# x transposed on TensorE again, and only h sent across the partitions by DMA, in the expert loop of an attention and experts kernel

## The diff under test

- Tiles' x is no longer sent across. TensorE transposes x of tile t + 1 between layer 1 of tile t and layer 2 of tile t - 1, in four transposes; ScalarE and VectorE each copy half of the result out of PSUM. GpSimd gathers the next x once TensorE has transposed the last.
- Rows and columns are numbered anew: chunk c of D or FF is every fourth or eighth column from c, and W1 and W2 are loaded in that order (`(p c)` for `(c p)`). So h is written to `shared` in plain order, each quarter of its columns crosses as a plain run, and the turn on VectorE reads it at a stride. The transposes on TensorE read x at a stride of four.
- h crosses in two steps: two DMAs once ScalarE's half of h is saved, two after VectorE's half.
- The second copy of W2 is made half by VectorE and half by ScalarE, each with its own semaphore.

```diff
-    w1_v = w1.rearrange("e (c p) f -> e p c f", p=P)
-    w2_v = w2.rearrange("e (c p) d -> e p c d", p=P)
+    w1_v = w1.rearrange("e (p c) f -> e p c f", p=P)
+    w2_v = w2.rearrange("e (p c) d -> e p c d", p=P)
...
         for t in (1, 2, 3):
-            if t == 1:
-                pool.wait_ge(xT_full, 1)
-            else:
-                pool.wait_ge(x_crossed_in, 16 * PARTS * (t - 1))
+            pool.wait_ge(xT_full, t)
             gather(t)
...
             with pool.If(t + 2 < count):
-                pool.wait_ge(x_crossed_in, 16 * PARTS * (t + 2))
+                pool.wait_ge(xT_full, t + 3)
                 gather(t + 3)
...
-            nc.scalar.activation(h_by_part[:, 0:FC // 2], h_ps[:, 0, :].rearrange("p (c to a) -> p c to a", to=PARTS, a=SUB),
-                                 ACT.Relu).then_inc(h_saved_a, 1)
...
+                act.wait_ge(h_crossed_in, CROSSED * t)
             nc.scalar.activation(h[:, 0:HALF], h_ps[:, 0, :], ACT.Relu).then_inc(h_saved_a, 1)
...
-        def cross_x(t, first=False):
-            act.wait_ge(gathered, 16 * (t + 1))
-            if not first:
-                act.wait_ge(x_turned, t - 1)
-            for to in range(PARTS):
-                act.dma_start(x_crossed[to * SUB:(to + 1) * SUB], x_by_part[:, to]).then_inc(x_crossed_in, 16)
+        def cross_h(t, half, first=False):
+            if half == 0:
+                act.wait_ge(h_saved_a, t + 1)
+                if not first:
+                    act.wait_ge(h_turned, t)
+            else:
+                act.wait_ge(h_saved_b, t + 1)
+            for to in range(half * PARTS // 2, (half + 1) * PARTS // 2):
+                act.dma_start(h_crossed[to * SUB:(to + 1) * SUB], h[:, to * HQ:(to + 1) * HQ]).then_inc(h_crossed_in, 16)
...
         copy_second1(0, first=True)
         save_x(0)
-        cross_x(1, first=True)
         save_h(0, first=True)
+        cross_h(0, 0, first=True)
         copy_second1(1)
-        cross_h(0, first=True)
+        save_x(1)
+        cross_h(0, 1)
+        copy_second2(0, first=True)
         with act.Fori(1, SLOTS) as t:
-            with act.If(t < last):
-                cross_x(t + 1)
+            with act.If(t < prior):
                 save_h(t)
+                cross_h(t, 0)
+                save_x(t + 1)
                 copy_second1(t + 1)
-                cross_h(t)
...
+                cross_h(t, 1)
+                copy_second2(t)
...
+        def every(rows, c, n):
+            return rows.rearrange("p (j c) -> p j c", c=n)[:, :, c]
+
+        def transpose_x(t):
+            pe.wait_ge(gathered, 16 * (t + 1))
             for c in range(DC):
-                last = nc.tensor.transpose(xT_ps[c // 2][:, c % 2 * P:(c % 2 + 1) * P], xg[:, c * P:(c + 1) * P], ident[:])
+                last = nc.tensor.transpose(xT_ps[c // 2][:, c % 2 * P:(c % 2 + 1) * P], every(xg, c, DC), ident[:])
             last.then_inc(xT_full, 1)
...
+        transpose_x(1)
+        layer1(1, now)
+        transpose_x(2)
+        layer2(0, before)
+        with pe.Fori(2, SLOTS) as t:
             with pe.If(t < last):
                 now, before = experts_of(t)
                 layer1(t, now)
+                transpose_x(t + 1)
                 layer2(t - 1, before)
...
-            nc.vector.transpose(hT.rearrange("p c (b of) -> p of (c b)", of=PARTS), h_crossed).then_inc(h_turned, 1)
+            nc.vector.transpose(hT.rearrange("p c (b of) -> p of c b", of=PARTS),
+                                h_crossed.rearrange("p of (a c) -> p of c a", c=FC)).then_inc(h_turned, 1)
...
-            for half in range(halves):
-                cols = slice(half * W2COLS // 2, (half + 1) * W2COLS // 2)
-                last = nc.vector.tensor_copy(second2[:, cols], wbuf[:, bass.ds(weights_at(expert) + W1COLS + cols.start, W2COLS // 2)])
-            last.then_inc(second2_ready, 1)
+            nc.vector.tensor_copy(second2[:, 0:W2COLS // 2], wbuf[:, bass.ds(weights_at(expert) + W1COLS, W2COLS // 2)]).then_inc(second2_ready_a, 1)
...
             with dve.If(t < last):
                 save_h(t)
-                turn_x(t + 1)
+                save_x(t + 1)
                 save_y(t - 1)
                 copy_second2(t)
                 turn_h(t)
```

More of the change, by code:

```diff
@@ L66 @@
 HQ = FF // PARTS
+CROSSED = 16 * PARTS
 EARLY = 2
@@ L1165, in experts @@
     h_crossed = lanes_done[:, 0:FF].rearrange("p (of q) -> p of q", of=PARTS)
-    x_crossed = lanes_done[:, FF:FF + D].rearrange("p (of q) -> p of q", of=PARTS)
-    x_by_part = xg.rearrange("p (c to a) -> p to c a", to=PARTS, a=SUB)
-    h_by_part = h.rearrange("p (to c a) -> p c to a", to=PARTS, a=SUB)
     psum = ctx.enter_context(nc.psum_tensor("psum2", [P, 8, BANK], F32))
@@ L1192, in experts @@
     xT_full, xT_saved_a, xT_saved_b = sem("xT_full"), sem("xT_saved_a"), sem("xT_saved_b")
-    x_crossed_in, x_turned = sem("x_crossed_in"), sem("x_turned")
     h_crossed_in, h_turned = sem("h_crossed_in"), sem("h_turned")
@@ L1200, in experts @@
     early_y_full, early_y_saved, early_out = sem("early_y_full"), sem("early_y_saved"), sem("early_out")
-    second1_ready, second2_ready = sem("second1_ready"), sem("second2_ready")
-    second2_last = sem("second2_last")
+    second1_ready, second2_ready_a, second2_ready_b = sem("second1_ready"), sem("second2_ready_a"), sem("second2_ready_b")
     def weights_at(expert):
@@ L1337, in save_h @@
             if not first:
-                act.wait_ge(h_crossed_in, 16 * PARTS * t)
-            nc.scalar.activation(h_by_part[:, 0:FC // 2], h_ps[:, 0, :].rearrange("p (c to a) -> p c to a", to=PARTS, a=SUB),
-                                 ACT.Relu).then_inc(h_saved_a, 1)
-        def save_last_h(t):
-            act.wait_ge(h_full, 2 * t + 1)
-            act.wait_ge(h_crossed_in, 16 * PARTS * t)
-            nc.scalar.activation(h[:, 0:HALF], h_ps[:, 0, :], ACT.Relu).then_inc(h_saved_a, 1)
-        def cross_h(t, first=False):
-            act.wait_ge(h_saved_a, t + 1)
-            act.wait_ge(h_saved_b, t + 1)
-            if not first:
-                act.wait_ge(h_turned, t)
-            for to in range(PARTS):
-                act.dma_start(h_crossed[to * SUB:(to + 1) * SUB], h[:, to * HQ:(to + 1) * HQ]).then_inc(h_crossed_in, 16)
+                act.wait_ge(h_crossed_in, CROSSED * t)
+            nc.scalar.activation(h[:, 0:HALF], h_ps[:, 0, :], ACT.Relu).then_inc(h_saved_a, 1)
         def save_x(t):
@@ L1380, in copy_second1, with copy_second2 @@
             last.then_inc(second1_ready, 1)
+        def copy_second2(t, first=False):
+            expert = second_of(act, t)
+            act.wait_ge(w_ready, expert + 1)
+            if first:
+                act.wait_ge(early_y_full, EARLY)
+            else:
+                act.wait_ge(y_done, t)
+            nc.scalar.activation(second2[:, W2COLS // 2:W2COLS], wbuf[:, bass.ds(weights_at(expert) + W1COLS + W2COLS // 2, W2COLS // 2)],
+                                 ACT.Copy).then_inc(second2_ready_b, 1)
         act.wait_ge(plan_ready, 1)
-        last = tile_count(act, less=1)
+        prior = tile_count(act, less=2)
         copy_second1(0, first=True)
         save_x(0)
-        cross_x(1, first=True)
         save_h(0, first=True)
+        cross_h(0, 0, first=True)
         copy_second1(1)
-        cross_h(0, first=True)
+        save_x(1)
+        cross_h(0, 1)
+        copy_second2(0, first=True)
         with act.Fori(1, SLOTS) as t:
-            with act.If(t < last):
-                cross_x(t + 1)
+            with act.If(t < prior):
                 save_h(t)
+                cross_h(t, 0)
+                save_x(t + 1)
                 copy_second1(t + 1)
-                cross_h(t)
[L1396 to L1400, removed]
+                cross_h(t, 1)
+                copy_second2(t)
+        last = tile_count(act, less=1)
+        save_h(prior)
+        cross_h(prior, 0)
+        save_x(last)
+        copy_second1(last)
+        cross_h(prior, 1)
+        copy_second2(prior)
+        save_h(last)
+        copy_second2(last)
         save_last_hT()
@@ L1479, in table @@
                 last.then_inc(table_full, 1)
-        def transpose_first_x():
-            pe.wait_ge(gathered, 16)
+        def every(rows, c, n):
+            return rows.rearrange("p (j c) -> p j c", c=n)[:, :, c]
+        def transpose_x(t):
+            pe.wait_ge(gathered, 16 * (t + 1))
             for c in range(DC):
-                last = nc.tensor.transpose(xT_ps[c // 2][:, c % 2 * P:(c % 2 + 1) * P], xg[:, c * P:(c + 1) * P], ident[:])
+                last = nc.tensor.transpose(xT_ps[c // 2][:, c % 2 * P:(c % 2 + 1) * P], every(xg, c, DC), ident[:])
             last.then_inc(xT_full, 1)
@@ L1490, in layer1 @@
                 pe.wait_ge(second1_ready, t + 1)
[L1491 to L1495, removed]
+                pe.wait_ge(xT_saved_a, t + 1)
+                pe.wait_ge(xT_saved_b, t + 1)
+                if not first_tile:
                     pe.wait_ge(h_saved_a, t)
```

(32 more changed lines are left out.)

## What the kernel has to compute

```python
def _attn_ref(q, k, v):                       # 4 x 8 heads, 1152 keys, head_dim 64
    q_pool = q.reshape(B, H, S // 2, 2, D).mean(axis=3)      # 576 queries
    scores = np.matmul(q_pool, k.transpose(0, 1, 3, 2)) / np.sqrt(D)
    attn = np.exp(scores - scores.max(-1, keepdims=True))
    attn = attn / (attn.sum(-1, keepdims=True) + 1e-09)
    return np.matmul(attn, v)

def _moe_ref(x, w_gate, w_local, w1, w2):     # x: 4 x 576 x 512, 8 experts, F = 1024
    logits = x @ w_gate
    local_gate = sigmoid(x @ w_local)
    for b in range(B):
        prev_e = -1
        for s in range(S):
            fresh_e = argmax(logits[b, s])
            e = fresh_e if s == 0 or local_gate[b, s] < 0.5 else prev_e
            prev_e = e
            p = softmax(logits[b, s])
            h = np.maximum(x[b, s] @ w1[e], 0.0)
            out[b, s] = p[e] * (h @ w2[e])
```

## The kernel as it stood

| | us |
|---|---|
| median of 3 runs | 808.53 |
| lowest, highest | 806.65, 810.12 |
| profiled execution, its time and its span | 809.22, 807.4 |
| TensorE matmul busy | 780.7 (97%) |
| VectorE, ScalarE, GpSimd busy | 488.2, 423.0, 362.2 |

### One profiled run, no edit

How to read it: one execution, slowest core, us unless ns; L and a number is a source line. 1 busy time by engine, 2 the same in 40 slices (tenths; PEclk the granted TensorE clock), 3 DMA queues, 4 the chain that set the end, 5 groups by cost and what they waited for, 6 DMA issues and landing times.

```text
span 807.4 us, 14341 instructions
## 1 busy us (share of the span) xinstructions
PE 780.7 (97%) x5115; PEld 508.5 (63%) x5116; DVE 488.2 (60%) x646; ACT 423.0 (52%) x841; POOL 362.2 (45%) x357
## 2 busy tenths in 40 slices
PE   7999999999999999999999999986999999999997
PEld 6787887887877877877878876732323333333333
DVE  5785766765765776866876764813443545455452
ACT  4776766766765765765865863124224232333221
POOL 4975665666666666666666712012122221122121
PEclk9999999999999999999999999997999999999999
DMA  6543243253153152253564002977986889853420
GB/s 236 176 135 94 82 154 97 75 161 98 66 163 103 60 162 78 100 162 96 171 177 123 17 12 57 369 263 168 252 255 149 250 234 268 214 117 86 98 65 21
DMA packets 98246, 114.33 MB, mean 142 GB/s; under 512 B 62398, under 2 KB 71632, under 8 KB 98195
## 3 DMA queue, kind: packets, MB, share of 16 engines
q1 hardware_dynamic: 48643, 88.85, 34.9%
q10 hardware_dynamic: 45984, 14.56, 9.1%
q0 software_dynamic: 3568, 10.23, 4.1%
HBM read 90.78 MB, written 9.99 MB: 125 GB/s over the span
## 4 chain that ended last, share of the span: by engine, by line
PE 89%; DMA 5%; DVE 2%; issue 2%; ACT 1%; ACTq 1%; DVEq 0%; POOL 0%; SPq 0%; POOLq 0%
PE psum L599 16%; PE psum L638 16%; PE psum L669 14%; PE psum L1521 12%; PE psum L1501 12%; PE psum L626 4%; DMA wbuf<-in_w 3%; PE psum L705 2%; PE psum L653 2%; PE psum L687 2%; PE psum L673 2%; PE psum L1422 1%; PE psum L1431 1%; DMA in_lane<-early_x 1%; PE psum L1535 1%
## 5 line engine op out<-in xcount | busy, mean ns | idle before, releaser
L984 DVE TENSOR_REDUCE negmax<-psum 128x1 f32<-128x1152 f32 x144 | 195.4, 1358 | 65.1 <-PE psum L599 46.8
L599 PE MATMUL psum<-kstack,qstack 128*128 128x384 f32 x756 | 165.3, 354 | 0.2
L638 PE MATMUL psum<-ident,probs 128*128 128x128 f32 x1152 | 159.5, 274 | 0.7 <-ACT pT L770 0.4
L770 ACT ACTIVATE pT<-psum 128x512 f32<-128x512 f32 x192 | 114.6, 597 | 55.8 <-PE psum L638 55.4
L638 PEld LDWEIGHTS psum<-ident,probs 128*128 128x128 f32 x1152 | 134.0, 140 | 14.1 <-issue 6.2
L1501 PE MATMUL psum<-wbuf,xgT 128*64 x288 | 128.4, 599 | 14.1 <-DVE xgT L1719 9.9
L1503 PE MATMUL psum<-second,xgT 128*64 128x512 f32 x288 | 128.5, 599 | 0.0
L599 PEld LDWEIGHTS psum<-kstack,qstack 128*128 128x128 f32 x756 | 127.8, 190 | 0.7 <-ACT probs L778 0.7
L778 ACT ACTIVATE probs<-psum,negmax 128x768 f32<-128x768 f32 x128 | 115.6, 903 | 17.1 <-DVE negmax L984 16.7
L1521 PE MATMUL psum<-wbuf,shared 128*64 x272 | 119.6, 592 | 0.6 <-DVE shared L1725 0.6
L1523 PE MATMUL psum<-second,shared 128*64 128x512 f32 x272 | 119.6, 592 | 0.0
(11 more groups left out here) (270 smaller groups left out, 994.8 us busy)
## 6 DMA issues: line engine op xcount, KB each, us to landing
wbuf<-in_w SPq DMA_DIRECT2D x64, 512.0 KB, 5.6
qraw<-in_q_t SPq DMA_DIRECT2D x31, 576.0 KB, 4.0
kraw<-in_k_t SPq DMA_DIRECT2D x30, 576.0 KB, 3.9
vraw<-in_v_t SPq DMA_DIRECT2D x16, 576.0 KB, 4.1
in_lane<-shared ACTq DMA_DIRECT2D x68, 128.0 KB
in_lane<-early_x ACTq DMA_DIRECT2D x68, 64.0 KB, 3.1
x_rows<-x_out SPq DMA_DIRECT2D x32, 128.0 KB, 2.2
second<-in_w SPq DMA_DIRECT2D x8, 512.0 KB, 6.1
```

The costliest lines, as they stand in the source:

```text
L599: last = nc.tensor.matmul(dst[:, third, 0:THIRD], qstack[p % 2][:, part, tile_cols(side, i)], kstack[p % 2][:, side, third * THIRD:(third ...
L638: last = nc.tensor.transpose(dst[:, i * P:(i + 1) * P], probs[side][:, i, c * P:(c + 1) * P], ident[:])
L770: nc.scalar.activation(pT[:, c, :], bank(f, c), ACT.Copy).then_inc(bank_free(f, c), 1)
L984: nc.vector.tensor_reduce(negmax[:, p % 2, col:col + 1], slot(f, i)[:, :, 0:THIRD], AX.XY, ALU.max, negate=True).then_inc(max_ready, 1)
```

## Measured

Run time stayed within half a per cent, up by 0.36%.

| | us |
|---|---|
| before, median of 20 runs | 806.75 (803.47 to 810.12) |
| after, median of 20 runs | 809.75 (808.13 to 811.93) |
| ratio, 95% interval | 1.0036 (1.0023 to 1.0050) |
| profiled execution after, its time and its span | 811.60, 809.7 |

What follows compares the result with a forecast made beforehand. TensorE was taken to bound the expert loop, so work added per tile is paid in full. Terms -9 + 3 + 9.5 - 2.5 + 0.3 us gave +1, forecast as 808.5 us, no change, range 802.5 to 814.

Steps and rivals of the forecast that it cites:

- sum of +1 us: Whole kernel: gains and costs of all terms together, +1 us, taken as no change; within 0.5% given chance 0.52.
- 0.6 us a tile, 9.5 us in all: Expert loop on TensorE: four transposes for each of 16 or 17 tiles, turn to full-width weights and back included.
- The stride as the way to the slower side: Transposes of x: weight loads at a stride of four take twice 140 ns, 0.56 us more a tile, giving 818 us.
- Tile 1 early by 9 us: Before layer 1 of tile 1: with transposes on TensorE it begins at about 543.6 instead of 552.77, giving back 9 us.
- 3 us lost again to tile 2's gather: After layer 1 of tile 1: tile 2's gather starts only with tile 1's transposes, landing near 553.5, layer 1 ending near 550.5.
- Gaps in the loop shrink by 2.5: Other gaps before layer 1, 3.9 us in all: shrink by 2.5 us as weight loads lose the rivalry of x's short runs.
- The copy of W2 and the turn of h change nothing: Before layer 2: the shared copy of W2 and the turn of h end well before they are needed; no effect.

## Looking back

### Why the prediction was wrong in its direction and near in its size

It forecast 808.5 us and no change, from a sum of +1 us; the change costs 3.0 us (1.0036, 1.0023 to 1.0050). Two steps failed: the price of the transposes was put too low, and the +1 us that was left of the sum was then taken for nothing. That 808.5 lies so near 809.75 is in part luck. The forecast stands on 808.53 us, the median of three runs of the kernel before, where twenty give 806.75. And the errors of the terms nearly cancel: in the two traces the transposes cost 3.8 us more than was forecast and tile 1 gave 1.8 less, while the gather of tile 2 cost 3 us less and the gaps gave 1.5 more. That leaves the sum only 1 us wrong.

**The main cause: the transposes cost more than the waits that they removed.** They sit on TensorE, which is busy all the time, in every tile. Each of 16 tiles pays 0.83 us: 0.68 us on the chain for four transposes, and 0.15 us because the first matmul pair behind them takes 0.57 us for 0.42. That is 13.3 us. Against it stand 7.2 us once, at tile 1, and some 4 us of gaps in the loop. With one transpose a tile instead of four, which leaves out three quarters of x, the kernel took 804.35 us instead of 809.75; with x of tiles 2 and later sent across again, and all else as changed, 803.25. So with all else as changed, transposing these tiles on TensorE turns a gain of 0.4% into a loss of 0.4%.

**The term that was mis-sized: 0.6 us a tile, 9.5 us in all.** It came from two rows of four transposes each, 0.45 and 0.66 us. The first stands between full-width matmuls. The second stands ahead of half-width ones, as in the loop, and the loop shows the same: 0.68 us, and then the slower pair on the way back. That pair was to be seen in the trace before, in the row right behind the 0.66 us, where the first pair takes 0.36 us and the others 0.21:

```profile
795.63 0.36 PE psum L1535
...
796.00 0.21 PE psum L1535
```

An estimate from these rows, 0.66 + 0.15 = 0.81 us a tile, would have given 13.0 us for the 13.3 measured. The runs split the price: 0.46 us a tile for the first transpose with the turn to full width and back, 0.12 us for each further one, and 0.1 us of the whole is for reading x at a stride of four. The Trainium skill, in "TensorE: Matmul & The Clock Gate", section "Part 4: PE-mode transpose", gives about 275 ns for a 128 x 128 transpose in a kernel, for bf16. The rows here, for float32, say 285 ns with plain reads and 309 with strided ones, and neither is the price, since the transposes overlap at 0.12 us from one to the next.

**The stride as the way to the slower side: right in kind, wrong in size.** It was feared that strided weight loads take twice 140 ns, 0.56 us a tile. They take 210 ns, and with x read as plain runs, 140 ns again, a tile was only 0.1 us shorter and the kernel took 807.97 us. Of the 0.28 us that four longer loads take, 0.1 shows; the rest hides behind the matmuls. So multiplying an overlapped duration by its count overstates it.

**Tile 1 early by 9 us: 7.2 in the profiled run, more where the gather was on time.** The gather took 6.65 us here for 4.79 before. TensorE stood 0.96 us for it ahead of the transposes and 0.97 us for the copies behind them, and then ran four pairs at half the clock, 1.06 us long for 0.59. In the run with plain-run transposes the gather landed in time, layer 1 began at 543.66 and the clock did not fall; that run was 0.6 us ahead already at tile 0's transposes, so the early start is some 8.5 us there.

**3 us lost again to tile 2's gather: between nothing and 1.6 us.** The 5.8 us ahead of the first gather were taken for the cost of any gather. They were that gather's own. The next one was issued 1.0 us after GpSimd had seen the transposes (544.65 to 545.68) and TensorE did not wait for it; layer 1 of tile 1 had ended late, at 554.2, though. With plain-run transposes, where it ended near 550.7, TensorE waited 0.26 us, the gather itself then taking 7.18 us for the 4.8 forecast; with h crossing in one step it waited 1.57 us. That step was wrong by 1.4 to 3 us in the kernel's favour and hid a part of the other error.

**Gaps in the loop shrink by 2.5: they shrank by 3 us of waiting, and about 4 in all.** One gap of 0.9 us is left, ahead of the last tile, before and after.

**"The copy of W2 and the turn of h change nothing": the step left out the two-step crossing of h, and that is worth 5.8 us.** With h crossing in one step the changed kernel took 815.51 us. Tile 0's h then landed 8.15 us after its last issue while weights were loading, and layer 2 waited 2.39 us and ran its first six pairs at the lower clock, 2.5 us more. In the kernel before with only tile 1 on TensorE the same wait was 6.19 us. That kernel took 804.23 us and not the 799.5 that an early start of 7.2 us would give: the early start was kept to the next meeting point (the next place where TensorE needs what another engine or a transfer brings) and given back there, as layer 1 of tile 2 began only 0.9 us earlier than before. In these two runs the early start pays only with h on its way sooner. The Trainium skill warns, in "TensorE: Matmul & The Clock Gate", section "HAM oscillation — how this bites in real kernels", that waits for DMA drop the clock. The trace agrees: behind the waits of 2.39 and 6.19 us for h, six pairs ran at 0.85 us for 0.43, at a granted clock of 0.50 (1.2 of 2.4 GHz).

What stays open: how the 0.46 us splits between the first transpose and the change of width, since no run put a full-width matmul there that is no transpose. How the copy of W2 by two engines fares alone was not tried; TensorE never waits for either copy of W2 in the trace after, nor before. And with x sent across again a part of what comes back is one wait of 3.6 us for an expert's weights, seen in the one traced execution.

### What to carry to other kernels

On a saturated engine count what is added once per tile by its start-to-start time in the place where it will stand, entry and return included (read the row behind it too), and set it against waits that occur once. An early start is worth what the next meeting point lets through: look at which transfer the next stage needs and whether its issue moved too. Moving x off the DMA queues did remove the waits inside the loop but for 0.9 us ahead of the last tile. Yet sending x across, a chain of gather, four issues, crossing and turn that takes about one tile's time, cost only half as much as the transposes did, a wait for weights included.

### What the runs showed of the hardware

- A wait of 1 us on TensorE could cost 1.7 us more: behind 0.96 us for the gather and 0.97 for the copies, four matmul pairs started 0.86 us apart for 0.43, at a granted clock of one half. In the five other changed or half-changed kernels the gather was on time, and there was no such stretch behind the same 0.97 us.
- Weight loads of 128 x 128 float32 at a stride of four elements took 210 ns for 140, and 0.09 to 0.1 us of four showed on the chain.
- VectorE's 32 x 32 turn of h at a read stride of eight took 2,141 ns after and 2,071 ns before, 3% more.
- With h crossing in two steps, its second half landed 4.8 us after its last issue in the profiled run of the changed kernel; in one step 8.15 us, in the same stretch of weight loads.
